# K laid out head by head, q and the first weight pieces issued from ScalarE, ten more buffers for the first group's weight pieces

## The diff under test

K's buffer gets V's order (head, row, column instead of row, head, column), so that one transfer brings both heads of a pair and each partition's run of a head is 1,536 bytes instead of 256. For the first group q and the pieces 0 and 1 are issued from ScalarE's queue. The 32 pieces of w_in and w_out (`OWN`) no longer go through two staging buffers: six have a buffer of their own, the others take turns in six more, most of them in memory that the first group's K, V and q leave free. ScalarE splits pieces 0 and 1 behind the first tile of turned q; GpSimd splits pieces 0 and 1 at once and the others only when x is made. K and V of group 1 for the first two pairs are fetched ahead of group 0's chunks.

```diff
-        k_pair = sb("k_sb", [P, 2, SJ, PAIR, DH])
+        k_pair = sb("k_sb", [P, 2, PAIR, SJ, DH])
...
+        AHEAD, RING = 6, 6
+        own_pieces = ([stage[n][:, :] for n in range(2)] +
+                      [first_loads[:, n, D + j * PIECE:D + (j + 1) * PIECE] for n in range(2) for j in range(2)] +
+                      [first_loads[:, 2 + n, j * PIECE:(j + 1) * PIECE] for n in range(2) for j in range(3)])
+
+        def own_piece(n):
+            return own_pieces[n] if n < AHEAD else own_pieces[AHEAD + (n - AHEAD) % RING]
...
+        def fetch_own_piece(eng, n):
+            c = n // 2
+            if n % 2 == 0:
+                eng.dma_start(own_piece(n).rearrange("p (k f) -> p k f", k=KC),
+                              w_in[:, c * P:(c + 1) * P].rearrange("(k p) f -> p k f", p=P)).then_inc(own_in[n % (AHEAD + RING)], 16)
+            else:
+                eng.dma_start(own_piece(n), w_out[c * P:(c + 1) * P, :]).then_inc(own_in[n % (AHEAD + RING)], 16)
...
+        def fetch_rows(eng, of, a, hp, to, signal):
+            batch = a.pair_of_batches() * 2 + a.kind
+            rows = of[bass.ds(batch, 1), PAIR * hp:PAIR * (hp + 1), :, :]
+            eng.dma_start(to[:, :, :, :].rearrange("p h j d -> p h (j d)"),
+                          rows.rearrange("b h (p j) d -> p (b h) (j d)", p=SP)).then_inc(signal, 16)
...
             def load_own_piece(n):
-                c = n // 2
-                if n >= 2:
-                    sp.wait_ge(piece_lo, n - 1)
...
+                if n >= AHEAD + RING:
+                    sp.wait_ge(piece_lo, n - RING + 1)
+                fetch_own_piece(sp, n)
...
             first = Group(0, 0)
-            for hp in range(2):
-                fetch_kv(first, hp, k_first[hp], v_first[hp], kv_in[hp])
-            fetch_q(first, 0, q_first[0], first_q_in[0])
-            for hp in range(2, HP):
-                fetch_kv(first, hp, k_first[hp], v_first[hp], first_kv_in[hp - 2])
-            for t in range(1, TILES):
-                fetch_q(first, t, q_first[t], first_q_in[t])
-            load_own_piece(0)
-            load_own_piece(1)
+            for hp in range(HP):
+                fetch_kv(first, hp, *first_kv(hp))
...
+            for n in range(2, AHEAD):
+                load_own_piece(n)
             load_modality(first)
+            sp.wait_ge(kv_ps, HP)
+            for n in range(AHEAD, AHEAD + 2):
+                load_own_piece(n)
...
-            load_own_piece(2)
-            load_own_piece(3)
...
-                        if c == KV_AT[hp]:
+                        if c == KV_AT[hp] and (m.c or hp >= 2):
                             load_kv(a, hp)
...
-                    if m.c == 0 and 2 * c + 4 < OWN:
-                        load_own_piece(2 * c + 4)
-                        load_own_piece(2 * c + 5)
+                    if m.c == 0 and c and 2 * c - 2 + AHEAD + RING < OWN:
+                        load_own_piece(2 * c - 2 + AHEAD + RING)
+                        load_own_piece(2 * c - 1 + AHEAD + RING)
...
             sp.wait_ge(xT_ps, TILES)
+            for hp in range(2):
+                load_kv(Group(0, 1), hp)
+            for n in range(AHEAD + 2, AHEAD + RING):
+                load_own_piece(n)
             all_groups(sp, group)
...
-            for n in range(4):
+            for n in range(AHEAD):
+                if n == 2:
+                    pool.wait_ge(x_lo_done, TILES)
                 split_own_piece(n)
...
+            first = Group(0, 0)
+            for t in range(TILES):
+                fetch_q(act, first, t, q_first[t], first_q_in[t])
+            for n in range(2):
+                fetch_own_piece(act, n)
             for t in range(TILES):
                 act.wait_ge(qT_ps, t + 1)
                 act.activation(qT_first[t], chunks(ps_qT_first[t][:, :]), ACT.Copy).then_inc(qT_done, 1)
+                if t == 0:
+                    for n in range(2):
+                        split_own_piece(n)
             for t in range(TILES):
                 act.wait_ge(heads_ps, t + 1)
                 act.activation(xn_first[t], ps_heads_first[t][:, :], ACT.Square).then_inc(squares_done, 1)
-            for n in range(2):
+            for n in range(2, 4):
                 split_own_piece(n)
```

More of the change, by code:

```diff
@@ L167, in routed_mlp_program @@
         K_V = SJ * PAIR * DH
-        xn_first = [xn[:, :]] + [k_all[:, :, :, :].rearrange("p j h d -> p (j h d)")[:, 0:D] for k_all in k_sb]
+        xn_first = [xn[:, :]] + [k_all[:, :, :, :].rearrange("p h j d -> p (h j d)")[:, 0:D] for k_all in k_sb]
         v_wide, v_sb = v_sb, [v_all[0:SP, :, :, :] for v_all in v_sb]
         k_wide, k_sb = k_sb, [k_all[0:SP, :, :, :] for k_all in k_sb]
-        k_first = k_sb + [first_loads[0:SP, 2 + n, 0:K_V].rearrange("p (j h d) -> p j h d", j=SJ, h=PAIR) for n in range(2)]
+        k_first = k_sb + [first_loads[0:SP, 2 + n, 0:K_V].rearrange("p (h j d) -> p h j d", h=PAIR, j=SJ) for n in range(2)]
         v_first = v_sb + [first_loads[0:SP, 2 + n, K_V:2 * K_V].rearrange("p (h j d) -> p h j d", h=PAIR, j=SJ)
@@ L174, in routed_mlp_program @@
         q_first = [q_sb[:, :]] + [first_loads[:, n, 0:D] for n in range(2)]
+        AHEAD, RING = 6, 6
[4 more added lines that the diff above has]
+            return own_pieces[n] if n < AHEAD else own_pieces[AHEAD + (n - AHEAD) % RING]
         qT_first = [tile_T[:, :, :]] + [stage_hi[n][:, :].bitcast(F32).rearrange("p (k t) -> p k t", t=P) for n in range(2)]
         norm_first = g_sb[:, 0:6 * TILES * H].rearrange("p (n h) -> p n h", n=6)
-        fetch_to, turn_to = (k_all[:, :, :, :].rearrange("p j h d -> p (j h d)")[:, 0:D] for k_all in k_wide)
+        fetch_to, turn_to = (k_all[:, :, :, :].rearrange("p h j d -> p (h j d)")[:, 0:D] for k_all in k_wide)
         v_flat = [v_all[:, :, :, :].rearrange("p h j d -> p (h j d)") for v_all in v_wide]
@@ L224, in routed_mlp_program @@
         y_rows = y_flat.rearrange("p (j k x) -> p j k x", j=BLOCKS, k=KC)
-        k_flat = k_pair[:, :, :, :, :].rearrange("p n j h d -> p (n j h d)")
+        k_flat = k_pair[:, :, :, :, :].rearrange("p n h j d -> p (n h j d)")
         y_turned = [k_flat[:, k_ * GROUP:(k_ + 1) * GROUP] for k_ in range(KC)]
@@ L295, in routed_mlp_program @@
         first_kv_in, first_q_in = [sem(f"first_kv_in{n}") for n in range(2)], [sem(f"first_q_in{n}") for n in range(TILES)]
+        own_in = [sem(f"own_in{n}") for n in range(AHEAD + RING)]
         const_in, mod_in = sem("const_in"), sem("mod_in")
@@ L359, in in_its_slot @@
         def in_its_slot(m, n):
-            return m.count(PER_GROUP // 2, (OWN - PER_GROUP) // 2 + n // 2 + 1)
+            return m.count(PER_GROUP // 2, n // 2 + 1 - PER_GROUP // 2)
         def in_its_tensor(m, n):
@@ L414, in q_loads, with fetch_k, fetch_v, fetch_q @@
             return [1 + (kind * GROUP + t * P < S < kind * GROUP + (t + 1) * P) for t in range(TILES)]
-        FIRST_KV = (HP // 2 - 1) * 48
+        FIRST_KV = (HP // 2 - 1) * 32
         Q_LOADS = [sum(q_loads(kind)) for kind in range(PERIOD)]
         MADE = 14
+        def fetch_own_piece(eng, n):
[5 more added lines that the diff above has]
+                eng.dma_start(own_piece(n), w_out[c * P:(c + 1) * P, :]).then_inc(own_in[n % (AHEAD + RING)], 16)
+        def fetch_k(eng, a, hp, k_to, signal):
+            fetch_rows(eng, k, a, hp, k_to, signal)
+        def fetch_v(eng, a, hp, v_to, signal):
+            fetch_rows(eng, v, a, hp, v_to, signal)
+        def fetch_rows(eng, of, a, hp, to, signal):
[3 more added lines that the diff above has]
+                          rows.rearrange("b h (p j) d -> p (b h) (j d)", p=SP)).then_inc(signal, 16)
+        def fetch_q(eng, a, t, q_to, signal):
+            start = a.kind * GROUP + t * P
+            for second, lo, hi in ((0, start, min(start + P, S)), (1, max(start, S), start + P)):
+                if lo < hi:
+                    rows = q[bass.ds(a.pair_of_batches() * 2 + second, 1), :, lo - second * S:hi - second * S, :]
+                    eng.dma_start(q_to[lo - start:hi - start, :].rearrange("p (h d) -> p h d", h=H),
+                                  rows.rearrange("b h s d -> s (b h) d")).then_inc(signal, 16)
+        def first_kv(hp):
+            return (k_first[hp], v_first[hp], kv_in[hp] if hp < 2 else first_kv_in[hp - 2])
         block = ctx.enter_context(nc.Block())
@@ L459, in fetch_kv @@
             def fetch_kv(a, hp, k_to, v_to, signal):
[L460 to L467, removed]
+                fetch_k(sp, a, hp, k_to, signal)
+                fetch_v(sp, a, hp, v_to, signal)
             def load_q(a, t):
@@ L471, in load_q @@
                 sp.sem_inc(passed, 1)
[L472 to L480, removed]
+                fetch_q(sp, a, t, q_sb, q_in)
             def load_modality(m):
@@ L668, in split_own_piece @@
                 if n % 2 == 0:
-                    pool.tensor_tensor(w_in_sb[:, c, 1, :, :], stage[0][:, :].rearrange("p (k f) -> p k f", k=KC),
```

(25 more changed lines are left out.)

## The program it belongs to

```python
def _attn_ref(q, k, v, g_norm):                   # q, k, v: (8, 8, 576, 64) f32
    kv = np.einsum('bhsd,bhse->bhde', k, v)
    out = np.einsum('bhsd,bhde->bhse', q, kv)
    rms = np.sqrt(np.mean(out * out, axis=-1, keepdims=True) + 1e-06)
    return (out / rms * g_norm).astype(np.float32)

def _moe_ref(x, w_in, w_out):                     # x (4608, 512), w_in (512, 2048), w_out (2048, 512)
    r = np.maximum(x @ w_in, 0.0)
    return ((r * r) @ w_out).astype(np.float32)

def _moe2_ref(x, modality_id, w_gate, modality_bias, w1, w2):   # 8 experts, w1 (8, 512, 1024), w2 (8, 1024, 512)
    logits = x @ w_gate + modality_bias[modality_id]
    e_idx = np.argmax(logits, axis=1)             # one expert a token
    gate_w = softmax(logits)[np.arange(N), e_idx]
    for e in range(E):
        mask = e_idx == e
        out[mask] = gate_w[mask, None] * (np.maximum(x[mask] @ w1[e], 0.0) @ w2[e])
    return out
```

## The kernel as it stood

| | before |
|---|---|
| time, median of 3 (lowest to highest) | 1433.97 us (1433.41 to 1436.82) |
| profiled execution: its time, span | 1433.46 us, 1431.6 us |
| busy share of the span: TensorE, VectorE, ScalarE, GpSimd | 97%, 58%, 43%, 35% |
| TensorE busy in 0 to 48, 48 to 80, 80 to 100, 100 to 200 us | 26.27, 28.46, 20.00, 99.09 us |
| ScalarE waits for w_in pieces to land, first 100 us | 20.7 us in 10 waits, longest 5.3 us |
| DMA packets in the first 100 us, of them under 512 B | 28986, 17585 |
| DMA rate in eight slices of 2.5 us from 2.5 us on | 239, 218, 199, 226, 225, 236, 134, 366 GB/s |

### Profiler output for the unedited kernel

One profiled execution on the slowest core, in us unless ns is written; L12 is line 12 of the kernel. 1 busy time (PEld: TensorE's weight loads), 2 busy tenths in 40 slices (PEclk: granted clock), 3 DMA queues, 4 the chain that ended last, 5 costly groups with the idle time before them and its releaser, 6 DMA issues. The chain is left out here.

```text
span 1431.6 us, 26596 instructions
## 1 busy us (share of the span) xinstructions
PE 1389.7 (97%) x8257; PEld 1269.9 (89%) x8257; DVE 825.9 (58%) x1886; ACT 616.0 (43%) x1309; POOL 495.6 (35%) x589
## 2 busy tenths in 40 slices
PE   4899999999999999999999999998999999999998
PEld 4799999999999999999999999996778888788886
DVE  3365656555564746565655656555556555555555
ACT  2354333333433333343333343335455555555553
POOL 2452313122322312231212223522555555555542
PEclk8999999999999999999999999999999999999999
DMA  7642766665566667376666555497797112861170
GB/s 167 170 122 88 180 157 200 135 197 127 165 156 188 152 184 165 121 182 152 200 135 202 126 163 148 140 275 264 269 356 250 51 46 69 300 232 51 50 274 21
DMA packets 210173, 237.38 MB, mean 166 GB/s; under 512 B 95453, under 2 KB 128637, under 8 KB 210050
## 3 DMA queue, kind: packets, MB, share of 16 engines
q1 hardware_dynamic: 200578, 215.90, 52.8%
q0 software_dynamic: 9472, 19.96, 4.2%
HBM read 148.07 MB, written 88.77 MB: 165 GB/s over the span
## 5 line engine op out<-in xcount | busy, mean ns | idle before, releaser
L677 POOL TENSOR_TENSOR stage<-stage,stage_hi 128x512 f32<-128x512 f32 x128 | 169.9, 1327 | 597.1 <-ACT stage_hi L1157 597.0
L1492 DVE TENSOR_TENSOR g_sb<-relu_sb 128x384 f32<-128x384 f32 x192 | 118.4, 617 | 292.9 <-ACT relu_sb L1215 282.7
L1215 ACT ACTIVATE relu_sb<-ps_h 128x384 f32<-128x384 f32 x192 | 94.2, 491 | 426.3 <-PE ps_h L824 420.5
L822 PE MATMUL ps_h<-xT_hi,weights 128*128 128x384 f32 x768 | 267.4, 348 | 6.9 <-POOL weights L669 4.0
L822 PE MATMUL ps_y<-g_hi,weights 128*128 128x384 f32 x768 | 261.5, 340 | 0.0
L824 PE MATMUL ps_h<-xT_hi,weights 128*128 128x384 f32 x768 | 258.3, 336 | 0.0
L823 PE MATMUL ps_h<-xT_lo,weights 128*128 128x384 f32 x768 | 258.2, 336 | 0.0
L824 PE MATMUL ps_y<-g_hi,weights 128*128 128x384 f32 x768 | 257.4, 335 | 0.0
L823 PE MATMUL ps_y<-g_lo,weights 128*128 128x384 f32 x768 | 257.0, 335 | 0.0
L1243 ACT ACTIVATE kv_sb<-ps_h 32x256 f32<-32x256 f32 x456 | 170.8, 374 | 120.9 <-PE ps_h L1009 114.8
L1009 PE MATMUL ps_h<-weights,xT_hi 128*128 128x512 f32 x624 | 174.1, 401 | 4.8 <-DVE xT_lo L1380 4.7
(11 more groups left out here) (241 smaller groups left out, 1768.6 us busy)
## 6 DMA issues: line engine op xcount, KB each, us to landing
stage<-in_moe_w SPq DMA_DIRECT2D x128, 256.0 KB, 2.9
w_hi<-stage_hi SPq DMA_DIRECT2D x128, 256.0 KB, 2.5
w_lo<-stage SPq DMA_DIRECT2D x128, 256.0 KB, 3.0
weights<-w_hi SPq DMA_DIRECT2D x32, 1024.0 KB, 7.4
weights<-w_lo SPq DMA_DIRECT2D x32, 1024.0 KB, 6.5
rows<-y_sb SPq DMA_DIRECT2D x48, 192.0 KB
k_sb<-in_k SPq DMA_DIRECT2D x60, 144.0 KB, 3.4
v_sb<-in_v SPq DMA_DIRECT2D x30, 288.0 KB, 4.2
```

The costliest lines, as they stand in the source:

```text
L677: pool.tensor_tensor(stage[n % 2][:, :], stage[n % 2][:, :], stage_hi[n % 2][:, :].bitcast(F32), ALU.subtract).then_inc(piece_lo, 1)
L822: pe.matmul(out_ap, lhs[0], rhs[0], start=start, stop=False)
L1215: act.activation(relu_sb[:, :], ps_h[c % 2][:, 0:GROUP], ACT.Relu).then_inc(h_read, 1)
L1492: dve.tensor_tensor(g_sb[:, :], relu_sb[:, :], relu_sb[:, :], ALU.mult).then_inc(g_done, 1)
```

## Forecast, written ahead of the run

TensorE, 97% busy, was taken to bound the kernel, with idle time to give only in the first 100 us. Terms 3 (K and V) + 2 (norm) + 3.5 (buffers) + 1 (clock) = 9.5 us gave 1424.5 us, range 1419.5 to 1429.5.

## On the chip

Faster: a run takes 0.55% less time than it did.

| | before | after |
|---|---|---|
| time, median of 5 (lowest to highest) | 1433.41 us (1432.36 to 1436.82) | 1425.36 us (1423.64 to 1426.38) |
| ratio after to before | | 0.9945, 95% interval 0.9932 to 0.9958 |
| profiled execution: its time, span | 1433.46, 1431.6 us | 1423.64, 1421.9 us |
| TensorE busy over the span | 1389.7 us | 1387.8 us |
| TensorE busy in 0 to 48, 48 to 80, 80 to 100 us | 26.27, 28.46, 20.00 us | 31.74, 31.98, 17.11 us |

The kernel is 8.05 us faster by the medians, 9.7 us by the two profiled spans. TensorE has 7.8 us less idle time (41.9 to 34.1 us) and 1.9 us less busy time. The row of TensorE's busy time by stretch shows the shape of it: the head and the first group gained, and the stretch behind them gave some back.

A forecast was written before the change was run, and what follows sets the result against it.

The forecast's parts named there:

- the norm: First norm at the start: GpSimd's splits of later pieces move behind it, its slow second step shortens; 2 us off the chain.
- K and V: Program head: longer K pieces, fewer issues and q on another queue bring the last KV product 3 us earlier, weights' cost deducted.
- the buffers: First group: twelve buffers take away most of TensorE's 4.0 us wait for weight pieces; 3.5 us.
- the clock: Half clock in 30 to 35 us after TensorE's idle norm stretch: the dip stays, perhaps shorter; 1 us.
- Where it acts: Only the program's head: every gain has to come from the start and the first group, TensorE having almost no idle behind.
- None of it given back.: Behind the start and first group: none of the 9.5 us is given back, since TensorE carries all that follows.
- The strongest way to the other side: Start: q and weights delay KV by 2 to 3 us, faster pieces bring more GpSimd and VectorE collisions; about 1437 us.

## Review

### Why the prediction was right, and where it was right by luck

The prediction was 1424.5 us, and 1425.36 us were measured: a gain of 8.05 us where 9.5 were forecast. The main cause of the gain is the first group of the MLP: with pieces fetched ahead into twelve buffers, TensorE's waits of 4.0 us for split pieces and of 2.7 us for a copy that a late piece delayed are gone. In the profiled pair the lead over the kernel before (how much sooner TensorE starts the same matmul) grew from 1.8 us at the first MLP product to 10.3 us some 40 us of work later, fell to 8.3 us behind the second norm of group 1 and was 9.7 us at the end. This rests on the traces: the buffers alone on the kernel before were not run. K's layout alone gave 1432.26 us against 1436.09 (ratio 0.9978), GpSimd's and ScalarE's new places for the splits alone a ratio of 0.9989 that is not clear of noise, and six buffers instead of twelve in the kernel after 1428.73 us (0.9942, from 0.9920 to 0.9964), not apart from the kernel after in time. Of the four terms of the sum the norm was sized well, K and V ten times too large, the buffers too small, the clock is within the scatter of single executions, and a loss was not forecast at all; the total came out because these cancel.

- Where it acts. The forecast said that everything comes from the start and the first group. That held: behind the first 142 us the lead in the profiled pair stays between 8.0 and 8.8 us for the next 800 us; 0.9 us more came in the experts' part behind them.
- K and V, forecast 3 us, measured 0.3 us (last KV product at 15.47 us instead of 15.76; down to 14.85 us in other kernels with the same issues). This step failed. The forecast counted some 5 us of gain less 2 us for weights. It took 366 GB/s, the rate at which zeros were being written in 2 KB pieces, as what long pieces give K. A packet of 1,536 bytes from K or V takes about 100 ns on its DMA engine, which makes 245 GB/s on 16 engines; six of 256 bytes take about 144 ns. K could gain 2 us at most. Then 512 KB of q that had been issued behind K and V and now, on ScalarE's queue, came beside them, and two pieces of weights ate most of that; the forecast priced the weights and left q out of the sum: with K's layout alone on the kernel before the last KV product came at 14.15 us, with q put back behind K and V in the kernel after at 14.63 us. The four pieces issued behind V did not matter (15.28 us with them held back). Issuing was hardly the limit: the last V was issued 5.8 us sooner, and the DMA engines had been short of work only up to 4 us (a DMA share of 0.73 from 2 to 4 us in the kernel before).
- The norm, forecast 2 us from keeping GpSimd's splits off its small steps, was sized well. Its first two steps fell from 1.21 and 1.18 us to 0.18 each, and TensorE's wait for the normalised x from 6.8 to 4.7 us; heads that came 0.5 us later left 1.8 us at the first MLP product. When GpSimd in the kernel after no longer waited for x ahead of piece 2, both steps were long again and 1.3 to 1.9 us of lead were gone.
- The buffers, forecast 3.5 us, were too small a term. TensorE's direct wait of 4.0 us for split pieces was read and did vanish, though with K's layout alone it was already 2.4 us. Behind it stood a second one: ScalarE, which works in order, waited for a piece, its relu came late, with it VectorE's copy of KV, and TensorE waited 2.7 us for that copy. The two together are 6.7 us. With twelve buffers the second was gone too; with six buffers the direct wait stayed away and this one was 1.9 us.
- The clock, forecast 1 us from a shorter dip behind the idle norm. The half clock lasted 10.2 us in the profiled execution before (26.7 to 36.9 us) and 6.8 us in the one after (28.1 to 34.9), and yet this gave nothing: its end came 2.0 us sooner and so did the MLP's start, by 1.8 us, and the lead was the same on both sides of it (1.8 and 1.9 us). A second trace of the same kernel had half clock only up to 29.8 us and was 2 us further ahead, though it took 3.6 us longer in the end. Another dip was not in the forecast: the trace before has half clock for 3.4 us from 71.1 us on (granted clock 0.66 in 70 to 75 us), behind the 2.7 us wait, where the trace after has 1.00. The lead grows by 4.0 us there, 2.7 by the wait and 1.3 by that clock. So the term is about its size, but by another stretch, and single executions scatter by 2 us around it: luck.
- "None of it given back." This failed too: 2.0 us were. In the kernel before two steps of the second norm of group 1 met a GpSimd split, in the kernel after four did, because the pieces are now split sooner and without gaps, and TensorE waited 2.9 us for x instead of 0.9. With the two splits of the chunk in which this norm falls moved to the next one and nothing else changed the wait was gone and the kernel took 1422.87 us, a ratio of 0.9902 (0.9878 to 0.9927) to the kernel before where the kernel after has 0.9945 and, on another chip, 0.9932 (0.9914 to 0.9950). The strongest way to the other side named such collisions; it gave them as a risk without a place or a price.

One dependence was not in the sum, that of the start on the buffers. The kernel before with nothing but its splits moved off the first norm started the MLP 2.1 us sooner, but TensorE then waited 5.3 us for weights instead of 4.0, and 1.1 us of the lead were left behind the second wait. It took 1433.23 us against 1435.88, a ratio of 0.9989 (0.9975 to 1.0004), not clear of noise, so how much of a sooner start reaches the end without the buffers stays open.

### What to carry to other kernels

Take the price of a transfer from packets of the same size and direction in the trace, and ask what moving another transfer to a second queue puts beside it: the queue is new, the DMA engines are the same. An engine that works in order passes a late load on to everything behind it, so look past the direct wait to what its next results feed; and a sooner start is worth no more than the next supply can follow. When a GpSimd stream is made denser, look where small VectorE steps on the chain will now fall beside it, and leave a gap there.

### What was not expected of the hardware

In the norms shown a VectorE step of 0.17 or 0.18 us that starts just behind a GpSimd tensor_tensor takes 1.13 to 1.21 us and ends just as that one does (24.42 + 1.18 = 25.60 us beside a split that runs from 24.30 to 25.56 us). The steps of 128x8 and 128x24 are hit alike, those with one input in SBUF as those with two. A step of the kernel after that starts later within a split, at 72.45 us of one that runs to 73.08, takes 0.65 us and ends with it too, so it is a whole wait and no slower rate. A reduction of 128x512 that starts within a split (at 96.03 us, in the kernel whose second norm was kept free of splits) takes its usual 0.68 us. The Trainium skill says the same of the wait ("SBUF — State Buffer", section "SBUF: two separate sides"): the port pair that VectorE and GpSimd share is "an **exclusive lock**, not a bandwidth split". The trace agrees.

The granted clock after TensorE's idle norm differed between two executions of one kernel: 0.50 and 1.00 in 30 to 35 us. What decided it is left open.
